# The last unit of a token mix is carried over the seam between two batch stages

### Which function is being tuned?

```python
q_p, k_p = phi(q), phi(k)                 # products of two 8-wide projections: 64 features
x = (q_p @ kv) / (q_p @ z + 1e-6)         # attention, heads joined to 128 channels
k = np.maximum(xk @ w_k, 0.0)             # channel mix; xk, xr blend x with the token before
x = sigmoid(xr @ w_r) * (k * k @ w_v)
h = np.maximum(x @ w_in, 0.0)             # token mix
u, v = h[..., :512], h[..., 512:]
v_n = (v - mean(v)) / np.sqrt(var(v) + 1e-6)
v_s = np.einsum('ts,bsd->btd', w_spatial, v_n) + b_spatial[None, :, None]
out = (u * v_s) @ w_out
```

### What does the change do?

Unit 11, the last of a stage, is split over the seam. Its first four sums are done in slot 23, three more in slot 0 of the next stage and two in slot 1; its gate is in slot 2, gate_hi and gate_lo in slot 3, the output product in slot 4 and the copy to the output buffer in slot 5. Units 2 to 10 are spread anew over slots 12 to 22, which puts the output products of units 9 and 10 into slot 23. In a stage with a token mix, the first value product and its Relu move ahead of the first up product. The loops over the two full stages on TensorE, VectorE and ScalarE are written out. Core of the diff:

```diff
-STEPS.update({... (7, 7, 7, 7, 8, 9, 9, 9, 9, 9, 9))})
+STEPS.update({... (8, 7, 7, 7, 7, 7, 7, 7, 8, 8, 8))})
+LAST = UNITS - 1
+CARRY_TAIL, CARRY_STEPS = 4, (3, 2)
+CARRY_GATE, CARRY_HI, CARRY_OUT, CARRY_COPY = 2, 3, 4, 5
+def carried(i, kind):
+    return KINDS[kind][1] and i > 1
...
 # ScalarE, last stage
                     value_relu(t)
+                    if t == CARRY_HI:
+                        gate_hi(LAST, i - 1)
+                    if t == CARRY_COPY:
+                        out_copy(NG - 1, i - 1)
                     if t == 3:
                         y_split(0, NG - 1)
...
 # ScalarE, full and final stages
+                if spatial and at == 0:
+                    value_relu(0)
                 relu(g, j)
-                last_slot = spatial and at == len(SLOTS) - 1
-                if last_slot:
-                    gate_hi(UNITS - 1)
...
+                if at == CARRY_HI and carried(i, kind):
+                    gate_hi(LAST, i - 1)
...
 # VectorE, last stage
                     if t == 3:
                         channel_lo(0, NG - 1)
+                    if t == CARRY_GATE:
+                        gate(LAST, i - 1, before_kind(kind))
+                    if t == CARRY_HI:
+                        gate_lo(LAST, i - 1)
...
 # VectorE, full and final stages
-                if last_slot:
-                    gate(UNITS - 1)
...
-                if last_slot:
-                    gate_lo(UNITS - 1)
-                elif spatial:
+                if spatial:
                     for unit in gated((g, j)):
                         gate(unit)
...
                         gate_lo(unit)
+                if at == CARRY_GATE and carried(i, kind):
+                    gate(LAST, i - 1, before_kind(kind))
+                if at == CARRY_HI and carried(i, kind):
+                    gate_lo(LAST, i - 1)
...
 # TensorE, last stage
                     value_project(t)
+                    if t < len(CARRY_STEPS):
+                        for s in range(CARRY_TAIL + sum(CARRY_STEPS[:t]), CARRY_TAIL + sum(CARRY_STEPS[:t + 1])):
+                            mix_step(LAST, s, i - 1, before_kind(kind))
+                    if t == CARRY_OUT:
+                        out_project(LAST, i - 1)
...
 # TensorE, full and final stages
+                if spatial and at == 0:
+                    value_project(0)
+                    if carried(i, kind):
+                        for s in range(CARRY_TAIL, CARRY_TAIL + CARRY_STEPS[0]):
+                            mix_step(LAST, s, i - 1, "full")
                 up(g, j)
...
-                    if at < NT:
+                    if 0 < at < NT:
                         value_project(at)
+                    if 0 < at < len(CARRY_STEPS) and carried(i, kind):
+                        for s in range(CARRY_TAIL + sum(CARRY_STEPS[:at]), CARRY_TAIL + sum(CARRY_STEPS[:at + 1])):
+                            mix_step(LAST, s, i - 1, "full")
+                    if at == CARRY_OUT and carried(i, kind):
+                        out_project(LAST, i - 1)
...
+                    if at == len(SLOTS) - 1:
+                        for s in range(CARRY_TAIL):
+                            mix_step(LAST, s)
...
-        with pe.Fori(1, B - 1) as i:
+        for i in range(1, B - 1):
             stages(i, "full")
```

More of the change, by code:

```diff
@@ L123, with before_kind @@
 STEPS = {slot: 0 for slot in SLOTS}
-STEPS.update({slot: n for slot, n in zip(SLOTS[HEAD_END + 1:], (7, 7, 7, 7, 8, 9, 9, 9, 9, 9, 9))})
-assert sum(STEPS.values()) == (UNITS - HEAD) * NT
+STEPS.update({slot: n for slot, n in zip(SLOTS[HEAD_END + 1:], (8, 7, 7, 7, 7, 7, 7, 7, 8, 8, 8))})
+LAST = UNITS - 1
+assert sum(STEPS.values()) == (LAST - HEAD) * NT
+CARRY_TAIL, CARRY_STEPS = 4, (3, 2)
+assert CARRY_TAIL + sum(CARRY_STEPS) == NT
+CARRY_GATE, CARRY_HI, CARRY_OUT, CARRY_COPY = 2, 3, 4, 5
+def before_kind(kind):
+    return "final" if kind == "last" else "full"
+def carried(i, kind):
+    return KINDS[kind][1] and i > 1
 OUT_AFTER = 3
@@ L131, in placed @@
     ends = {n: HEAD_END for n in range(HEAD)}
-    gates, done = {}, 0
+    gates, done = {LAST: len(SLOTS) + CARRY_GATE}, 0
     for at, slot in enumerate(SLOTS):
@@ L137, in placed @@
                 ends[HEAD + done // NT - 1] = at
-    for n in range(UNITS):
+    for n in range(LAST):
         gates[n] = max(ends[n], gates.get(n - 1, 0)) + 1
@@ L143 @@
 GATES = placed()
-assert GATES[UNITS - 1] < len(SLOTS)
+assert GATES[LAST - 1] < len(SLOTS)
 def gated(slot):
@@ L154, in put_out @@
     at = SLOTS.index(slot)
-    return [n for n in range(UNITS) if min(GATES[n] + 1, len(SLOTS) - 1) == at]
+    return [n for n in range(LAST) if min(GATES[n] + 1, len(SLOTS) - 1) == at]
 def projected(slot):
@@ L201, in a_order @@
         for g, j in SLOTS:
+            o += [("v", 0)] if spatial and (g, j) == SLOTS[0] else []
             o.append(("up", g, j))
@@ L207, in a_order @@
                 o.append(("kproj", K_SLOT[g, j]))
-            if spatial and (g, j) in V_SLOT:
+            if spatial and V_SLOT.get((g, j)):
                 o.append(("v", V_SLOT[g, j]))
@@ L653, in value_hi, with gate_hi, out_copy @@
                 copy(vn_hi[t][:, :], value_tile(t)[:, :]).then_inc(sm["vn_hi_set"], 1)
-            def gate_hi(unit):
+            def gate_hi(unit, i=i):
                 n, e = tok(unit // NC)[1], (i - 1) * UNITS + unit
                 act.wait_ge(sm["gt_set"], e + 1)
-                if unit > 0:
-                    act.wait_ge(sm["out_used"], e)
+                wait(act, sm["out_used"], e)
                 copy(gt_hi[:, 0:n], gt[unit % 2][:, 0:n]).then_inc(sm["gt_hi_set"], 1)
-            def out_copy(g):
+            def out_copy(g, i=i):
                 n = tok(g)[1]
@@ L709, in stages @@
                 square(g, j)
-                if spatial and not last_slot:
+                if spatial:
                     for unit in gated((g, j)):
                         gate_hi(unit)
+                if at == CARRY_HI and carried(i, kind):
+                    gate_hi(LAST, i - 1)
                 if j == R_SLOT:
@@ L716, in stages @@
                     k_maps(K_SLOT[g, j])
-                if spatial and at < NT:
+                if spatial and 0 < at < NT:
                     value_relu(at)
@@ L738, in stages @@
                             out_copy(unit // NC)
+                    if at == CARRY_COPY and carried(i, kind):
+                        out_copy(NG - 1, i - 1)
                     if 2 <= at < NT + 2:
@@ L745, in _ @@
         stages(0, "first")
-        with act.Fori(1, B - 1) as i:
+        for i in range(1, B - 1):
             stages(i, "full")
@@ L942, in value_lo, with gate, gate_lo @@
                   .then_inc(sm["vn_lo_set"], 1)
-            def gate(unit):
+            def gate(unit, i=i, kind=kind):
                 g, c = divmod(unit, NC)
                 n, e = tok(g)[1], (i - 1) * UNITS + unit
-                drained(("u", unit))
+                dve.wait_ge(sm["a_drained"], a_use(i, ("u", unit), kind)[1] + 1)
                 dve.wait_ge(sm["s_full"], e + 1)
-                if unit > 1:
-                    dve.wait_ge(sm["out_used"], e - 1)
+                wait(dve, sm["out_used"], e - 1)
                 v_.tensor_tensor(gt[unit % 2][:, 0:n], mix_bank(kind, unit)[:, 0:n], u[c][:, 0:n], ALU.mult) \
                   .then_inc(sm["gt_set"], 1)
-            def gate_lo(unit):
+            def gate_lo(unit, i=i):
                 n, e = tok(unit // NC)[1], (i - 1) * UNITS + unit
@@ L1051, in _ @@
         stages(0, "first")
-        with dve.Fori(1, B - 1) as i:
+        for i in range(1, B - 1):
             stages(i, "full")
@@ L1211, in value_project, with mix_step @@
                       True, True).then_inc(sm["a_full"], 1)
-            def mix_step(unit, s):
+            def mix_step(unit, s, i=i, kind=kind):
                 g, c = divmod(unit, NC)
@@ L1228, in mix_step @@
                     pe.wait_ge(sm["gt_set"], (i - 1) * UNITS + unit - units_at_once + 1)
+                if s == 0 and unit == 1:
+                    wait(pe, sm["gt_set"], (i - 1) * UNITS)
                 if unit == 0:
@@ L1239, in stages, with out_project @@
             step = [HEAD * NT]
-            def out_project(unit):
+            def out_project(unit, i=i):
                 g, c = divmod(unit, NC)
                 n, e = tok(g)[1], (i - 1) * UNITS + unit
-                if c == 0 and g > 0:
-                    pe.wait_ge(sm["ob_set"], (i - 1) * NG + g)
+                if c == 0:
+                    wait(pe, sm["ob_set"], (i - 1) * NG + g)
                 pe.wait_ge(sm["gt_lo_set"], e + 1)
```

### What does the profiler show before the change?

How to read it: one execution, slowest core, us unless ns; L and a number is a source line. 1 busy time by engine, 2 the same in 40 slices (tenths; PEclk the granted TensorE clock), 3 DMA queues, 4 the chain that set the end, 5 groups by cost and what they waited for, 6 DMA issues and landing times.

```text
span 497.5 us, 8022 instructions
## 1 busy us (share of the span) xinstructions
PE 472.4 (95%) x2784; PEld 439.4 (88%) x2784; DVE 267.5 (54%) x567; ACT 243.1 (49%) x529; POOL 52.4 (11%) x97
## 2 busy tenths in 40 slices
PE   8999979999999998999999998999999999999996
PEld 8856657889999997988999998897899998899996
DVE  4366788784254336976253434778434434843221
ACT  2396579783234336876233333888333333532221
POOL 4300002320000000430000000233000000420000
PEclk9999999999999999999999999999999999999999
DMA  7970001002001001002000000000000000000000
GB/s 230 401 178 18 8 10 58 2 3 61 2 0 33 2 17 44 28 0 62 0 0 32 0 1 15 27 1 0 2 0 17 2 16 14 0 1 1 17 17 13
DMA packets 12284, 16.57 MB, mean 33 GB/s; under 512 B 1184, under 2 KB 10272, under 8 KB 12256
## 3 DMA queue, kind: packets, MB, share of 16 engines
q1 hardware_dynamic: 10656, 10.89, 7.1%
q0 software_dynamic: 1456, 5.30, 3.2%
q10 hardware_dynamic: 144, 0.00, 0.0%
HBM read 13.96 MB, written 2.23 MB: 33 GB/s over the span
## 4 chain that ended last, share of the span: by engine, by line
PE 81%; DVE 9%; ACT 4%; issue 3%; DMA 1%; SPq 0%; DVEq 0%; POOL 0%; ACTq 0%; POOLq 0%
PE bank L1064 22%; PE bank L1066 20%; PE bank L1065 20%; PE bank L1139 3%; PE bank L1103 3%; PE bank L1176 2%; PE bank L1157 2%; PE bank L1236 2%; PE bank L1235 2%; DMA vraw<-vx 1%; PE bank L1126 1%; DVE ws_lo L791 1%; PE bank L1114 1%; PE bank L1089 1%; PE bank L1071 1%
## 5 line engine op out<-in xcount | busy, mean ns | idle before, releaser
L1064 PE MATMUL bank<-ws_hi,vn_hi 128*128 128x384 f32 (+1 forms) x384 | 127.7, 332 | 6.2 <-DVE vn_lo L941 4.8
L1066 PE MATMUL bank<-ws_hi,vn_lo 128*128 128x384 f32 (+1 forms) x384 | 126.1, 328 | 0.0
L1065 PE MATMUL bank<-ws_lo,vn_hi 128*128 128x384 f32 (+1 forms) x384 | 126.1, 328 | 0.0
L1064 PEld LDWEIGHTS bank<-ws_hi,vn_hi 128*128 128x128 f32 x384 | 72.1, 188 | 10.1 <-DVE vn_lo L941 7.4
L1065 PEld LDWEIGHTS bank<-ws_lo,vn_hi 128*128 128x128 f32 x384 | 72.2, 188 | 0.6
L1066 PEld LDWEIGHTS bank<-ws_hi,vn_lo 128*128 128x128 f32 x384 | 72.1, 188 | 0.0
L606 ACT ACTIVATE k<-bank 128x384 f32<-128x384 f32 (+1 forms) x96 | 45.2, 471 | 48.6 <-PE bank L1066 33.5
L642 ACT ACTIVATE u<-bank 128x384 f32<-128x384 f32 (+1 forms) x48 | 22.8, 474 | 75.3 <-PE bank L1066 75.0
L499 POOL TENSOR_TENSOR rstd<-mv,scalars 128x1 f32<-128x1 f32 x36 | 16.5, 459 | 380.5 <-DVE mv L927 380.5
L515 ACT ACTIVATE gt_hi<-gt 128x384 fp32r<-128x384 f32 (+1 forms) x48 | 24.3, 506 | 59.2 <-PE bank L1066 42.9
L957 DVE TENSOR_TENSOR gt_lo<-gt,gt_hi 128x384 fp32r<-128x384 f32 (+1 forms) x48 | 25.6, 534 | 48.3 <-ACT gt_hi L515 48.3
(11 more groups left out here) (129 smaller groups left out, 910.7 us busy)
## 6 DMA issues: line engine op xcount, KB each, us to landing
ws<-wsT POOLq DMA_DIRECT2D x8, 544.0 KB, 9.0
kraw<-kT SPq DMA_DIRECT2D x4, 544.0 KB, 4.2
vraw<-vx SPq DMA_DIRECT2D x4, 528.0 KB, 4.7
qraw<-qT SPq DMA_DIRECT2D x8, 192.0 KB, 2.9
outT<-ob SPq DMA_DIRECT2D x8, 192.0 KB, 1.9
qraw<-qT SPq DMA_DIRECT2D x4, 160.0 KB, 2.2
outT<-ob SPq DMA_DIRECT2D x4, 160.0 KB, 1.8
raw_half<-wsT POOLq DMA_DIRECT2D x2, 272.0 KB, 15.6
```

Of the source, the lines that this page charges most:

```text
L1064: mm(dst, w[0], x[0], start=start, stop=False)
L1065: mm(dst, w[0], x[1], start=False, stop=False)
L1066: return mm(dst, w[1], x[0], start=False, stop=stop)
```

### How long did it take before?

| | before |
|---|---|
| median of 3 runs | 499.82 us (499.24 to 501.81) |
| profiled execution: time, span | 499.27 us, 497.5 us |
| PE (TensorE matmul) busy | 472.4 us, 95% of the span |
| VectorE (DVE), ScalarE (ACT), GpSimd (POOL) busy | 267.5, 243.1, 52.4 us |
| granted TensorE clock | 0.999 |
| chain that ended last, by engine | PE 81%, DVE 9%, ACT 4%, issue 3%, DMA 1% |

### What happened to the run time?

New time over old: 1.008, so slower.

| | before | after |
|---|---|---|
| median | 500.53 us (6 runs) | 504.52 us (503.39 to 505.97, 6 runs) |
| ratio after to before, 95% interval | | 1.008 (1.0052 to 1.0109) |
| profiled execution: time, span | 499.27, 497.5 us | 503.39, 501.6 us |
| PE busy | 472.4 us | 473.2 us |
| mean granted TensorE clock | 0.999 | 0.991 |

What follows compares the result with a forecast made beforehand. TensorE, busy 95% of the span, was taken as the bound, so its idle time decides. Last stage +4.6, middle seams +1.9, recovery about 1.1 and 0.3, unrolling nothing: +5.1 us, giving 504.9 us (502.4 to 507.2).

Steps and rivals of the forecast that it cites:

- TensorE's wait for gt_lo at the seams stays: Three seams: waits of about 1.1 us each remain, since the last slot still ends in two output products sharing one gt_hi buffer.
- The last stage costs 4.6 us: Last stage's opening: output product precedes the first token sums; TensorE idles 6.0 us for gate_lo, net +4.6 us.
- Both middle seams pay 0.95 us each: Seams into the two middle stages: gate_lo follows x_tok in VectorE's list, costing about 0.95 us per seam, +1.9 us.
- The early value product and the carried sums win back about 1.4 us: Stage openings: these recover about 1.1 of the 2.0 us spent waiting on xk_lo, and some 0.3 us elsewhere.
- Writing out the loops does nothing: Loops over the two full stages: unrolling them was taken as nothing in the time.
- The strongest way to the other side: Last stage: VectorE reaches gate_lo when TensorE does, the 1.2 us wait vanishes, time about 498 us; chance of faster 0.05.

### Why was the prediction right, and where its sum was off?

The forecast was 504.9 us, slower by 5.1; the measured median was 504.52, slower by 4.0. Direction and main cause held. That the two times lie only 0.4 us apart is in part luck: the loss itself was missed by 1.1 us, and the kernel before had 500.53 us in the six runs of the comparison, 0.7 more than the 499.82 that the forecast started from.

The main cause is one wait of 5.33 us at the opening of the last stage. TensorE takes the carried unit's output product after value product 4 and in front of the first token sums, and that product needs the unit's gate (sums times u) as a high and a low part. VectorE makes the gate only at the end of its work on tile 2 (424.15 us, with the sums done by about 420.00) and the low part (gate_lo, tile gt_lo) at the end of its work on tile 3 (427.34 us), behind the second value tile's low part and y_lo. Shown: with that product moved behind two tiles of sums, in the last stage alone, the wait vanished (0.8 us for vn_lo came in its place) and the kernel took 498.58 us against 500.03 before (ratio 0.9981, 0.9963 to 1.0); with gate and its conversions one tile earlier in the lists the wait fell to 2.14 us and the kernel took 501.28 us.

The table measures the last stage from its first value product to the end of the span, in one profiled execution of each kernel. Before, the stage had 17 carried matmuls less (14 of the sums, 3 of the output product), 2.50 us at 0.147 us each; they are added.

| kernel | last stage to the end | against before |
|---|---|---|
| before, 497.5 - 420.05 + 2.50 | 79.95 us | |
| changed, 501.6 - 415.93 | 85.67 us | +5.7 |
| changed, TensorE kept busy in the wait, 500.7 - 416.61 | 84.09 us | +4.1 |
| changed, gate one tile earlier, 499.4 - 418.48 | 80.92 us | +1.0 |
| changed, output product after value product 6, 496.0 - 416.16 | 79.84 us | -0.1 |

Point by point, each step of the forecast in a few words and then what was measured:

- TensorE's wait for gt_lo at the seams stays, about 1.1 us at each of three: right. It was 1.15 us at all three. The last slot still ends in two output products that share one gt_hi buffer, and at the last seam ScalarE's gt_hi waited 1.77 us for the first of them before it could write the buffer for the second.
- The last stage costs 4.6 us, because TensorE reaches the output product before gate_lo is done: the mechanism was right, the size was off in two ways. The wait was 5.33 us, not 6.0 (gate_lo was done 11.9 us after the stage's first value product, not 12.4, and TensorE was there at 6.6, not 6.4), in place of the wait of 1.22 us for vn_lo before: 4.1 us net. Not foreseen was the granted clock: it was 0.57 on average between 428 and 432 us, and output product, gate projection and first sums ran partly at 1.2 GHz instead of 2.4. With 28 extra matmuls, whose results are not used, put into the wait, the stretch from the output product to value product 5 took 3.20 us and not 4.80, so the lower clock cost 1.6 us. Together 5.7 us.
- Both middle seams pay 0.95 us each, because gate_lo stands behind x_tok (the attention's output) in VectorE's list, +1.9: nearly right, the waits were 0.83 and 0.82 us, 1.7 in all.
- The early value product and the carried sums win back about 1.4 us at the openings of the stages: this term was mis-sized, by half. With the value product moved to the front, the first full stage's opening was shorter by 0.73 us, and each middle seam, up to the first sum of slot 4 and with the work of the stage ahead, by 0.16 us although it pays 0.83: 0.73 + 2 x (0.16 + 0.83) = 2.7 us. At the middle seams TensorE's waits for three results of VectorE shrank: that for qp (0.33 and 0.20 us) disappeared, that for xk_lo (0.16 and 0.25 us) too, and that for y fell from 0.88 to 0.64 us. These make 0.7 of the 1.0 us per seam; where the rest lies isn't shown, nor how much the value product and the carried sums brought there each. The first full stage has no carried sums, so its 0.73 us are put down to the value product moved ahead, by the traces alone.
- Writing out the loops does nothing: right as far as the runs tell, 499.78 against 500.03 us for it alone (ratio 1.0003, 0.9979 to 1.0027).
- The strongest way to the other side, that VectorE makes gate_lo in the last stage by the time TensorE is there: it didn't; gate_lo was done 5.3 us late.

The sum of the traces: +5.7 in the last stage, -0.7 at the first full stage, -0.3 at the middle seams, and -0.5 us from before the first token mix, where the two executions already differed, for a reason that wasn't looked for (the first stage's last product of the channel mix began at 70.57 against 71.11 us). That is 4.2 us, and the spans differ by 4.1. Two misses, the clock that was left out (1.6 us) and the recovery that was taken too small (by 1.3 us), have opposite signs; that they nearly cancel is luck, and it is part of why the forecast lies so near.

The Trainium skill, "TensorE: Matmul & The Clock Gate", section "Architectural detail: the array is 16x 32x32, not 1x 128x128", says that ScalarE and VectorE take their queues strictly in order and that TensorE can pull weight loads ahead of matmuls in flight. The trace agrees: gt_hi was ready at 425.13 us, gate_lo started at 427.34, and TensorE left sums alone whose tile was ready at 423.83. The same page of the Trainium skill, section "What's actually happening", gives the clock two levels, 1.2 and 2.4 GHz. The trace agrees here too: matmuls of 384 columns started 0.32 us apart after the wait and 0.18 us apart later.

### What carries over to other kernels?

When work is carried over a seam, walk through each engine's list on the far side and ask where its last conversion stands and what the consumer has behind it; a stage of another shape (here the last one) needs its own places. A product that waits belongs behind work that is ready: moving one product by two tiles was worth 5.9 us by the medians (504.52 and 498.58 us) and 5.8 in the traced last stage. And a long wait of TensorE should be charged with the slower matmuls after it, here 1.6 us for 5.3 us of waiting, while one of 2.1 us had no such cost.

### What was not expected of the hardware?

The granted clock fell within a wait of 5.33 us (0.50 from 425 to 428 us) and came back only some 3.5 us after its end (0.32 us from matmul to matmul up to 431.4 us), but stayed at 1.00 through a wait of 2.14 us. In the kernel with the earlier gate it also fell between 30 and 40 us (0.84), in a part that the edit doesn't touch; the mean clock of its ten runs lay between 0.992 and 0.996. Eight of 29 runs of the kernel before had 0.994 or 0.995 too, so the edit doesn't cause it alone; what does stays open.
